# A two-phase attention and MLP kernel: joint state rows, a half-width query product and a new opening order in phase one, the first convolution tap moved ahead of a copy in phase two

## The chip, the cores and the metric

One NeuronCore of a Trainium2 chip runs the whole kernel as one launch. The metric is device time in microseconds, the median of several runs of the program. Engines are named as in the profile: PE is TensorE, DVE is VectorE, ACT is ScalarE, POOL is GpSimd, SP is SyncE, which issues the loads and stores.

## The reference

Three layers over 4 batches, 768 tokens and 8 heads of 48 elements (384 model columns):

```
f = sigmoid(f_logit)
for t: state = f[t][:, None] * state + outer(k[t], v[t]);  x[t] = q[t] @ state      # per batch and head
x = x + relu(layernorm(x) * g_ln @ w_ch1) @ w_ch2                                   # 384 -> 1536 -> 384
h = relu(x @ w_in);  c[s] = conv_w[0]*h[s-1] + conv_w[1]*h[s] + conv_w[2]*h[s+1]    # 384 -> 1024
out = (h * sigmoid(c)) @ w_out                                                      # 1024 -> 384
```

## The kernel before

**Two phases.** Phase one computes the recurrence and the first MLP for eight units of 384 tokens (half a batch), each of three chunks of 128 tokens, and writes the result to a scratch tensor x2d. Phase two computes the second MLP with its convolution for six tiles of 512 tokens. All large products are three matmuls each (high by high, low by high, high by low part), with high and low parts made by ACT and DVE.

**The recurrence** is a tree. K and Q of a unit lie as 128 partitions (two heads of 48 rows, each padded to 64) by chunk, head pair and token. `baseK` multiplies the even tokens of K by the gates of their odd neighbours, `baseQ` multiplies Q by its gates. At level n, `pT` multiplies neighbouring totals of the gates into the next table of totals, `pK` scales one half of the blocks of K by such a total, `pQ` the other half of the blocks of Q, all on DVE. `score` n on PE (96 small matmuls for a whole unit, 64 or 32 for a part) multiplies K by Q into two banks, and `mask` (levels 0 to 2, two halves each, DVE) or `copy` (levels 3 to 5, ACT) puts the scores into AT. `score` n waits for `pQ` n and for the mask or copy of level n-1; `pK` n+1 waits for `score` n. `pQ` 0 signals through prep_ready, and waits for base_ready, which `baseQ` gives.

**The chunks' ends.** `ktr` transposes K, `ktok` copies it (ACT), `kv` multiplies it by V; `sscale` (L891 to L899) scales the state by the chunk's total CHUNK, `st` (L901 to L909) adds kv's product. Both are two DVE instructions, one per head of the pair, of 48 partitions by 192: a head's state lies in its own rows and its own 48 of 96 columns, so that for the first unit one matmul of 128 rows serves two heads (`y_ahead`). `y` multiplies Q by the state and AT by V; `xadd`, `norm`, `pow` (POOL), `xn`, `xnt`, `xh`, `xl` make the normalised, transposed input of the MLP, and `up` g and `down` g (PE), `hhi` (ACT) and `hlo` (DVE) are the MLP in 12 groups of 128 columns.

**The order of the work** is written out by hand and the same list is walked by every engine, each taking its own steps. `START` covers the opening: the first unit in two parts (".a" is its first chunk, ".0" the two others as far as the tree goes), the tree and ends of unit 1, the tree of unit 2. It also holds the MLP's weights: `whi` and `wlo` (ACT) and `wsub` (PE, 3 matmuls of half a weight block) make high and low parts, and fifteen `warm` steps of two matmuls each are there for PE alone. The first `up` waits for `xl2.0` and for sixteen `wlo`. `PERIOD` is the order of units 1 to 5. SP has its own order, `LOADS`: the weight block n+4 (W4.0 and so on) waits for the `wsub` pair of block n, and the loads behind it wait with it: the gates of unit 1 (F0.1) stand behind W4, Q of unit 1 (Q0.1) behind W6, the gates of unit 2 (F0.2) behind W8.

**Phase two** walks 48 steps i in `turn_of`. In a turn PE does the up product of one group of the next tile (L1392 to L1394 on W3) and the down product of step i-3 (the same lines on W4). ACT does, in this order: `gate` of i-2 (copy to GHI, L1330), sigmoid of i-1 (L1323), the copy of the up product's new rows to HB (L1308), and the first tap of i (HB times CW to TB, L1317). DVE does the low part GLO of i-2 (L1382), the product of i-1 (L1377), and the second and third tap of i (L1368 twice), which wait for the first tap and for h_ready. The third tap of a tile reads the first new row of the next one, which is why h_ready is asked for a group of the next tile; the first tap reads the row to the left. `down` waits for GLO. In the last tile's stretch a turn with an up product is followed, five times, by one without.

## Time and profile before

| | us |
|---|---|
| median of 3 runs | 710.28 (706.78 to 712.21) |
| the profiled execution | 707.31 |
| its span, first to last instruction | 705.6 |
| PE busy in it | 683.2 (97%) |
| DVE busy in it | 510.1 (72%) |
| ACT busy in it | 300.9 (43%) |
| last `xl` of unit 0 ends, first `up` starts | 70.97, 71.02 |
| phase two's first up product starts | 498.67 |
| last matmul ends | 702.3 |

The span is counted from the first instruction; 1.7 us of the profiled execution lie around it. A timeline row gives start, duration, engine, line, operation, tiles and count, and in brackets the idle time of the engine ahead of it with what ended it. A row of stages gives the length of the stage, then busy time and instruction count of each engine, and the granted clock of PE.

### The profile page before, as it was taken

Reading aid. Unit: us, or ns where it says so; the run is one execution under the profiler, and the core shown is the slowest. Engines: PE = TensorE matmul, PEld = TensorE weight load, DVE = VectorE, ACT = ScalarE, POOL = GpSimd, SP = SyncE. Lnnn points to the kernel's source line nnn. Section 1 sums busy time; section 2 is a strip of 40 time slices with the busy share of each in tenths; the row PEclk is TensorE's granted clock in tenths of the full one; section 3 lists DMA queues with packets and bytes.
Section 4 is the critical chain, followed back from the end, with each engine's and each line's share of the span. In section 5 each row is a group of like instructions: output and inputs, shape, how many; then the busy total and the mean of one; then the engine's idle time right before and its main releaser. Section 6 shows DMA issues by size and latency. Waiting matters only on the chain.

```text
span 705.6 us, 20779 instructions
## 1 busy us (share of the span) xinstructions
PE 683.2 (97%) x9086; PEld 612.9 (87%) x9086; DVE 510.1 (72%) x958; ACT 300.9 (43%) x569; POOL 150.6 (21%) x173
## 2 busy tenths in 40 slices
PE   5898999999999999999999999999999999999996
PEld 4677989899999999999999999999878888888884
DVE  5998988689588778778868854435058676759885
ACT  3373721521521431341342242234257665757765
POOL 5112013333253145244224423300000000000000
PEclk9999999999999999999999999999999999999999
DMA  8534320423422432242242112054200112020102
GB/s 334 205 103 146 106 102 3 182 91 116 167 92 103 129 142 104 103 170 103 93 163 75 59 40 107 4 171 123 88 1 0 44 47 80 10 90 1 46 0 90
DMA packets 20490, 67.60 MB, mean 96 GB/s; under 512 B 1840, under 2 KB 7472, under 8 KB 20400
## 3 DMA queue, kind: packets, MB, share of 16 engines
q1 hardware_dynamic: 20400, 66.28, 26.9%
q8 instruction: 71, 1.16, 0.7%
q14 instruction: 19, 0.16, 0.1%
HBM read 56.83 MB, written 9.44 MB: 94 GB/s over the span
## 4 chain that ended last, share of the span: by engine, by line
PE 89%; DVE 6%; issue 2%; ACT 2%; DMA 1%; SPq 0%; DVEq 0%; ACTq 0%
PE bank L1146 15%; PE bank L1148 14%; PE bank L1147 14%; PE bank L1392 8%; PE bank L1394 8%; PE bank L1393 8%; PE bank L1039 7%; PE bank L1085 3%; PE bank L1079 2%; DVE TB L1368 2%; PE bank L1130 1%; PE bank L1055 1%; PE bank L1116 1%; PE bank L1031 1%; PE bank L1140 1%
## 5 line engine op out<-in xcount | busy, mean ns | idle before, releaser
L707 ACT ACTIVATE HHI<-bank 128x384 fp32r<-128x384 f32 x96 | 47.2, 492 | 172.0 <-PE bank L1148 171.9
L1146 PE MATMUL bank<-XH,W1H 128*128 128x384 f32 x288 | 100.3, 348 | 0.8 <-DVE XL L936 0.8
L1146 PE MATMUL bank<-HHI,W2H 128*128 128x384 f32 x288 | 99.0, 344 | 0.0
L1148 PE MATMUL bank<-HHI,W2L 128*128 128x384 f32 x288 | 96.6, 335 | 1.2 <-issue 1.2
L1147 PE MATMUL bank<-HLO,W2H 128*128 128x384 f32 x288 | 96.6, 336 | 0.6 <-issue 0.6
L1148 PE MATMUL bank<-XH,W1L 128*128 128x384 f32 x288 | 96.6, 335 | 0.0
L1147 PE MATMUL bank<-XL,W1H 128*128 128x384 f32 x288 | 96.5, 335 | 0.0
L1368 DVE SCALAR_TENSOR_TENSOR TB<-HB,CW,TB 128x512 f32<-128x512 f32 x96 | 72.2, 752 | 27.7 <-ACT TB L1317 26.0
L940 DVE SCALAR_TENSOR_TENSOR HLO<-bank,HHI 128x384 fp32r<-128x384 f32 x96 | 53.1, 555 | 50.6 <-ACT HHI L707 49.5
L1039 PEld LDWEIGHTS bank<-Q,K 48*64 48x64 f32 (+4 forms) x3840 | 53.2, 127 | 17.4 <-issue 17.3
L1039 PE MATMUL bank<-Q,K 48*64 48x32 f32 (+4 forms) x3840 | 58.2, 213 | 6.5 <-DVE AT L841 2.9
L802 DVE TENSOR_TENSOR K<-K,TOT 128x768 f32<-128x768 f32 (+2 forms) x54 | 46.8, 867 | 21.2 <-PE bank L1031 14.6
L1392 PE MATMUL bank<-GHI,W4H 128*128 128x512 f32 x144 | 56.7, 394 | 2.7 <-DVE GLO L1382 2.7
L1393 PE MATMUL bank<-XBL,W3H 128*128 128x512 f32 x144 | 57.1, 397 | 0.0
L1394 PE MATMUL bank<-XBH,W3L 128*128 128x512 f32 x144 | 57.1, 397 | 0.0
L1392 PE MATMUL bank<-XBH,W3H 128*128 128x512 f32 x144 | 57.1, 396 | 0.0
L1146 PEld LDWEIGHTS bank<-XH,W1H 128*128 128x128 f32 x288 | 54.0, 188 | 2.7 <-DVE XL L936 1.0
L1393 PE MATMUL bank<-GLO,W4H 128*128 128x512 f32 x144 | 56.1, 389 | 0.0
L1394 PE MATMUL bank<-GHI,W4L 128*128 128x512 f32 x144 | 56.0, 389 | 0.0
L1148 PEld LDWEIGHTS bank<-HHI,W2L 128*128 128x128 f32 x288 | 54.1, 188 | 1.5 <-issue 1.5
L1147 PEld LDWEIGHTS bank<-HLO,W2H 128*128 128x128 f32 x288 | 54.1, 188 | 0.9 <-issue 0.9
L1146 PEld LDWEIGHTS bank<-HHI,W2H 128*128 128x128 f32 x288 | 54.1, 188 | 0.5
(135 smaller groups left out, 1321.5 us busy)
## 6 DMA issues: line engine op xcount, KB each, us to landing
NEAR<-near SPq DMA_DIRECT2D x21, 960.0 KB, 4.8
K<-k SPq DMA_DIRECT2D x7, 768.0 KB, 5.9
F<-f SPq DMA_DIRECT2D x7, 768.0 KB, 7.2
...
```

What stands on the lines that cost most here:

```text
L707: nc.scalar.activation(HHI[:, g % RA], ub[g % 2][:, 0:T], ACT.Relu).then_inc(hh_ready, 1)
L802: tt(blocks(Kc, 1 << st, 0), blocks(Kc, 1 << st, 0), spread(p, st, 1), ALU.mult)
L940: nc.vector.scalar_tensor_tensor(out=HLO[:, g % RA], in0=ub[g % 2][:, 0:T], scalar=0.0, in1=HHI[:, g % RA].bitcast(F32), op0=ALU.max, op1= ...
L1039: ins = mm(scores[keys, par, at:at + QUARTER], K[u.par][rows, c, j, keys], right[:, :, 1, :], start=True, stop=True)
L1085: ins = mm(pair[0][half, par, D * j:D * j + D], AT[u.par][:, c, h, half], V[u.par][:, c, D * h:D * h + D], start=new and j == 0, stop=True ...
L1146: mm(dst, ah, bh, start=start, stop=False, **kw)
L1147: mm(dst, ah, bl, start=False, stop=False, **kw)
L1148: return mm(dst, al, bh, start=False, stop=stop, **kw)
L1368: nc.vector.scalar_tensor_tensor(out=row, in0=h_line(t, g, tap), scalar=CW[:, g, tap:tap + 1], in1=row, op0=ALU.mult, op1=ALU.add).then_in ...
L1392: mm(dst, ah, bh, start=start, stop=False, **kw)
L1393: mm(dst, ah, bl, start=False, stop=False, **kw)
L1394: return mm(dst, al, bh, start=False, stop=stop, **kw)
```

## The change

Four edits.

1. `START` is reordered, `PERIOD` has `pT0` ahead of `baseQ0`. The set of steps is the same.
2. `baseQ` multiplies only the even tokens of Q; `pQ` 0 multiplies the odd ones by the first table of totals (the product of both gates) in place of one gate, and base_ready is given by `pT` 0.
3. The state keeps the form with 96 columns only for chunks 0 and 1 of the first unit; elsewhere both heads lie in columns 0 to 47, and `sscale` and `st` are one instruction of 128 partitions by 192 each.
4. In phase two ACT does the first tap ahead of the copy of the new rows (`turn_of`), and DVE's wait for h_ready stands between its two taps instead of ahead of them.

```diff
--- before.py
+++ after.py
@@ -338,8 +338,8 @@
         TREE = ("gates", "even", "odd", "self", "baseK", "baseQ", "pT", "pK", "pQ", "score", "mask", "copy")
 
         PERIOD = steps("""
-            hlo0 up0 up1 xacc0 nsum0 xacc1 xacc2 ktr0 near0 sscale0 y0 hhi0 kv0 hlo1 hlo2 st0 baseK0 ktok0 up2
-            baseQ0 down0 up3 down1 hlo3 up4 down2 hhi1 pT0 pQ0 xadd0 norm0 hlo4 hlo5 up5 xn0 up6 nsum1 mask0 mask1
+            hlo0 up0 up1 xacc0 nsum0 xacc1 xacc2 ktr0 near0 sscale0 y0 hhi0 kv0 hlo1 hlo2 st0 baseK0 ktok0 up2 pT0
+            baseQ0 down0 up3 down1 hlo3 up4 down2 hhi1 pQ0 xadd0 norm0 hlo4 hlo5 up5 xn0 up6 nsum1 mask0 mask1
             score0 gates0 hhi2 neary0 gates1 hhi3 hlo6 pK1 pT1 pQ1 near1 xadd1 down3 down4 sscale1 ktr1 pow0 hhi4
             st1 norm1 pK2 pT2 pQ2 xl0 hlo7 hhi5 hhi6 neary1 mask2 y1 pow1 kv1 up7 ktok1 xh0 mask3 score1 hhi7 near2
             xnt0 up8 neary2 nsum2 down5 up9 mask4 mask5 sscale2 pow2 hlo8 pK3 hhi8 ktr2 score2 hhi9 hlo9 down6
@@ -373,33 +373,33 @@
             return [(steps(word.split(".")[0])[0], word.split(".")[1]) for word in text.split()]
 
         START = placed("""
-            even0.a gates1.a gates1.0 baseK0.a baseQ0.a odd0.a even0.0 warm0.0 baseK0.0 self0.a pT0.a pQ0.a
-            baseQ0.0 whi0.0 diag0.0 pT0.0 whi1.0 pQ0.0 odd0.0 wsub0.0 self0.0 score0.a pK1.a mask0.a wlo0.0 whi2.0
-            wlo1.0 wlo2.0 near0.1 pT1.a wsub1.0 pQ1.a mask1.a pK1.0 pT1.0 mask2.a gates0.1 wlo3.0 wlo4.0 warm1.0
-            warm2.0 pK2.a pT2.a score0.0 score1.a wsub2.0 wsub3.0 warm3.0 warm4.0 whi3.0 neary0.1 gates1.1 score1.0
-            mask0.0 score2.a wlo5.0 wsub4.0 whi4.0 wsub5.0 score2.0 wsub6.0 copy3.a copy3.0 warm5.0 score3.a
-            mask1.0 pQ1.0 score3.0 mask3.a copy4.a pQ2.a pK2.0 pT2.0 wlo6.0 copy4.0 mask4.a wlo7.0 whi5.0 warm6.0
-            score4.a wsub7.0 warm7.0 pK3.a mask2.0 pQ2.0 score4.0 wlo8.0 mask3.0 mask5.a copy5.a copy5.0 wlo9.0
-            pow0.0 wsub8.0 pT3.a pQ3.a pK3.0 ktok0.0 warm8.0 mask4.0 pT3.0 xadd0.0 pQ3.0 warm9.0 score5.a mask5.0
-            warm10.0 pK4.a warm11.0 score5.0 whi6.0 ktok1.0 wsub9.0 wlo10.0 wsub10.0 pow1.0 pT4.a pQ4.a baseK0.1
-            pK4.0 ktr0.0 y0.0 kv0.0 pT4.0 pQ4.0 pK5.a baseQ0.1 ktr1.0 score0.1 pT5.a pQ5.a pK5.0 pT5.0 pQ5.0 pK6.a
-            pT6.a wsub11.0 wsub12.0 warm12.0 warm13.0 pQ6.a pK6.0 ktr2.0 pT6.0 pT0.1 kv1.0 y1.0 pQ6.0 pQ0.1
-            azero0.2 wlo11.0 nsum0.1 st0.0 norm0.0 score1.1 mask0.1 mask1.1 sscale1.0 pK1.1 pT1.1 pQ1.1 st1.0 xn0.0
-            norm1.0 xadd1.0 wlo12.0 pK2.1 pT2.1 mask2.1 mask3.1 xn1.0 norm2.0 warm14.0 y2.0 xl0.0 xnt0.0 wsub13.0
-            pQ2.1 xn2.0 whi7.0 near1.1 wsub14.0 xadd2.0 xl1.0 ktok2.0 kv2.0 sscale2.0 st2.0 xh0.0 pow2.0 pK3.1
-            wlo13.0 wlo14.0 xh1.0 xnt1.0 xacc0.0 xh2.0 xl2.0 score2.1 mask4.1 pT3.1 pQ3.1 mask5.1 wlo15.0 wlv8.0
-            whi8.0 xnt2.0 wsub15.0 hlo0.0 hlo1.0 gates0.2 hhi0.0 xacc1.0 baseK0.2 pK4.1 pT4.1 pQ4.1 hlo2.0 whi9.0
...
+            baseK0.a even0.a odd0.a pT0.a baseQ0.a self0.a pQ0.a gates1.a gates1.0 even0.0 warm0.0 score0.a
+            baseK0.0 odd0.0 warm1.0 whi0.0 whi1.0 diag0.0 pT0.0 near0.1 pK1.a pT1.a wsub0.0 mask0.a wlo0.0 baseQ0.0
+            wsub1.0 pQ0.0 score0.0 self0.0 mask1.a pQ1.a warm2.0 mask0.0 mask1.0 score1.a warm3.0 wsub2.0 whi2.0
+            pK1.0 warm4.0 pT1.0 pQ1.0 score1.0 pK2.a score2.a mask2.a mask3.a pT2.a pQ2.a pK2.0 pT2.0 mask2.0
+            wsub3.0 mask3.0 warm5.0 wlo1.0 score2.0 gates0.1 pQ2.0 gates1.1 wsub4.0 wsub5.0 wlo2.0 score3.a
+            score3.0 pK3.a pT3.a pQ3.a warm6.0 score4.a mask4.a wlo3.0 wlo4.0 whi3.0 wsub6.0 mask4.0 mask5.0
+            score4.0 wsub7.0 pK3.0 pT3.0 mask5.a copy3.a pQ3.0 copy3.0 wlo5.0 whi4.0 pK4.a pT4.a warm7.0 pQ4.a
+            wsub8.0 baseK0.1 pK4.0 pK5.a pT4.0 wlo6.0 warm8.0 warm9.0 copy4.a score5.a pQ4.0 copy4.0 pT0.1 baseQ0.1
+            score5.0 pK5.0 pT5.0 wlo7.0 pT5.a pQ5.a warm10.0 pQ5.0 warm11.0 pK6.a pT6.a pK6.0 pQ6.a whi5.0 copy5.a
+            wsub9.0 pT6.0 wlo8.0 ktr0.0 pQ6.0 y0.0 pQ0.1 kv0.0 score0.1 copy5.0 wlo9.0 ktok0.0 whi6.0 wsub10.0
+            ktr1.0 nsum0.1 st0.0 neary0.1 xadd0.0 norm0.0 mask0.1 mask1.1 wsub11.0 ktok1.0 pow0.0 pK1.1 pT1.1
+            warm12.0 pQ1.1 ktr2.0 sscale1.0 st1.0 warm13.0 kv1.0 y1.0 score1.1 pow1.0 xn0.0 pow2.0 wlo10.0 wlo11.0
+            wsub12.0 wsub13.0 norm1.0 pK2.1 warm14.0 y2.0 xnt0.0 azero0.2 kv2.0 pT2.1 pQ2.1 xadd1.0 ktok2.0 xn1.0
+            gates0.2 gates1.2 wsub14.0 mask2.1 xnt1.0 mask3.1 xl0.0 wsub15.0 score2.1 norm2.0 sscale2.0 near1.1
+            st2.0 xl1.0 xn2.0 xacc0.0 xnt2.0 mask4.1 xl2.0 pK3.1 pT3.1 pow0.1 mask5.1 wlo12.0 whi7.0 wlo13.0
+            xadd2.0 xh0.0 wlo14.0 xh1.0 xh2.0 pQ3.1 baseK0.2 hlo0.0 pK4.1 pT4.1 wlo15.0 xacc1.0 up0.0 up1.0 pQ4.1
+            score3.1 pT0.2 hlo1.0 hhi0.0 wlv8.0 neary1.1 baseQ0.2 pK5.1 whi8.0 copy3.1 azero1.2 pT5.1 hhi1.0 pQ5.1
...
@@ -445,9 +445,17 @@
 
             return {"kv": bank[1], "xnt": bank[2]}[kind] if u.first else yb
 
-        def state(u, c):
-
-            return ST[(u.index * NC + c) % 2]
+        def split_state(u, c):
+
+            return u.first and c in (0, 1)
+
+        def state(u, c, par=None):
+
+            one = ST[(u.index * NC + c) % 2]
+            if par is None:
+                return one[:, :, 0:D]
+            at = D * par if split_state(u, c) else 0
+            return one[HALF * par:HALF * par + D, :, at:at + D]
 
         def stage(j):
             a = STAGE[j % NS]
@@ -764,7 +772,8 @@
                 dve.wait_ge(q_ahead if p.ahead else q_in[u.par], 16 if p.ahead else u.nth(16, 16))
                 if u.first:
                     dve.wait_ge(odd_done[p.ahead], 1)
-                tt(Q[u.par][:, p.chunks], Q[u.par][:, p.chunks], F[:, p.chunks], ALU.mult).then_inc(base_ready[p.ahead], 1)
+                Qc, Fc = flat(Q[u.par], p), flat(F, p)
+                tt(blocks(Qc, 1, 0), blocks(Qc, 1, 0), blocks(Fc, 1, 0), ALU.mult)
 
             def self_(p, _):
                 u = p.u
@@ -804,14 +813,16 @@
             def pT(p, st):
                 two = products(p, st).rearrange("p (n two) -> p n two", two=2)
                 to = CHUNK[p.u.par] if st == LEVELS else TOT[2 << st]
-                tt(to[:, p.chunks].rearrange("p c n -> p (c n)"), two[:, :, 0], two[:, :, 1], ALU.mult)
+                ins = tt(to[:, p.chunks].rearrange("p c n -> p (c n)"), two[:, :, 0], two[:, :, 1], ALU.mult)
+                if st == 0:
+                    ins.then_inc(base_ready[p.ahead], 1)
 
             def pQ(p, st):
                 if st == 0:
                     dve.wait_ge(base_ready[p.ahead], p.u.count(1, 1))
                 Qc = flat(Q[p.u.par], p)
-                tt(blocks(Qc, 1 << st, 1), blocks(Qc, 1 << st, 1), spread(p, st, 0), ALU.mult
-                   ).then_inc(prep_ready[p.ahead], 1)
+                by = spread(p, st, 0) if st else TOT[2][:, p.chunks].rearrange("p c n -> p (c n)").unsqueeze(2)
+                tt(blocks(Qc, 1 << st, 1), blocks(Qc, 1 << st, 1), by, ALU.mult).then_inc(prep_ready[p.ahead], 1)
 
             def mask(p, i):
                 st, g = divmod(i, 2)
@@ -889,23 +900,27 @@
                     dve.wait_ge(const_ready, 2)
                 dve.wait_ge(y_done, u.count(NC, c))
                 dve.wait_ge(st_ready, u.count(NC, c))
-                for par in range(2):
-                    rows, cols = slice(HALF * par, HALF * par + D), slice(D * par, D * par + D)
-                    to, of = state(u, c)[rows, :, cols], state(u, c - 1)[rows, :, cols]
-                    if c == 0 and u.half == 0:
-                        ins = nc.vector.memset(to, 0.0)
-                    else:
-                        ins = tt(to, of, CHUNK[u.par][rows, c, :].unsqueeze(2).broadcast_to([D, NP, D]), ALU.mult)
+                if c == 0 and u.half == 0:
+                    ins = nc.vector.memset(state(u, c), 0.0)
+                elif split_state(u, c - 1):
+                    for par in range(2):
+                        by = CHUNK[u.par][HALF * par:HALF * par + D, c, :].unsqueeze(2).broadcast_to([D, NP, D])
+                        ins = tt(state(u, c, par), state(u, c - 1, par), by, ALU.mult)
+                else:
+                    by = CHUNK[u.par][:, c, :].unsqueeze(2).broadcast_to([P, NP, D])
+                    ins = tt(state(u, c), state(u, c - 1), by, ALU.mult)
                 ins.then_inc(st_scaled, 1)
 
             def st_(u, c):
                 dve.wait_ge(kv_done, u.count(NC, c + 1))
                 dve.wait_ge(st_scaled, u.count(NC, c + 1))
-                for par in range(2):
-                    rows, cols = slice(HALF * par, HALF * par + D), slice(D * par, D * par + D)
-                    kvp = bank_of("kv", u)[rows, 0:NP * D].rearrange("p (j e) -> p j e", j=NP)
-                    st = state(u, c)[rows, :, cols]
-                    ins = tt(st, st, kvp, ALU.add)
+                kvp = bank_of("kv", u)[:, 0:NP * D].rearrange("p (j e) -> p j e", j=NP)
+                if split_state(u, c):
+                    for par in range(2):
+                        to = state(u, c, par)
+                        ins = tt(to, to, kvp[HALF * par:HALF * par + D], ALU.add)
+                else:
+                    ins = tt(state(u, c), state(u, c), kvp, ALU.add)
                 ins.then_inc(st_ready, 1)
 
             def norm(u, c):
@@ -1056,7 +1071,7 @@
                 ins.then_inc(ktr_done, 1)
 
             def y(u, c):
-                before, new = state(u, c - 1), c == 0 and u.half == 0
+                new = c == 0 and u.half == 0
                 if u.first and c == 0:
                     pe.wait_ge(copy_done[1], COPIED)
                 elif c == 0 or u.first and c == 1:
@@ -1070,13 +1085,13 @@
                 if not new:
                     pe.wait_ge(st_ready, u.count(NC, c))
                 if u.first:
-                    y_ahead(u, c, before, new)
+                    y_ahead(u, c, new)
                     return
                 for j in range(NP if not new else 0):
                     for par in range(2):
-                        rows, cols = slice(HALF * par, HALF * par + D), slice(D * par, D * par + D)
+                        rows = slice(HALF * par, HALF * par + D)
                         for half in (slice(0, HALF), slice(HALF, C)):
-                            mm(pair[0][half, par, D * j:D * j + D], Q[u.par][rows, c, j, half], before[rows, j, cols],
+                            mm(pair[0][half, par, D * j:D * j + D], Q[u.par][rows, c, j, half], state(u, c - 1, par)[:, j, :],
                                start=j == 0, stop=True, skip_group_check=True)
                 for j in range(NP):
                     for par in range(2):
@@ -1087,13 +1102,13 @@
                                      skip_group_check=True)
                 ins.then_inc(y_done, 1)
 
-            def y_ahead(u, c, before, new):
+            def y_ahead(u, c, new):
 
                 to = bank[0]
                 for j in range(NP):
                     if not new:
                         for half in (slice(0, HALF), slice(HALF, C)):
-                            mm(to[half, 2 * D * j:2 * D * (j + 1)], Q[u.par][:, c, j, half], before[:, j, :], start=True,
+                            mm(to[half, 2 * D * j:2 * D * (j + 1)], Q[u.par][:, c, j, half], ST[(c - 1) % 2][:, j, :], start=True,
                                stop=True, skip_group_check=True)
                     for h in (2 * j, 2 * j + 1):
                         for half in (slice(0, HALF), slice(HALF, C)):
@@ -1246,9 +1261,9 @@
             def turn_of(i, up):
                 behind("gate", i - 2)
                 behind("conv", i - 1)
+                behind("taps", i)
                 if up is not None:
                     do("up", *up)
-                behind("taps", i)
                 behind("down", i - LAG)
                 if 0 < i - LAG <= len(ORDER) and ORDER[i - LAG - 1][1] == G2 - 1:
                     do("evac", TILES[ORDER[i - LAG - 1][0]], 0)
@@ -1362,13 +1377,13 @@
                     zero()
                     dve.wait_ge(zero_ready, 1)
                 dve.wait_ge(tap0_ready, i + 1)
-                dve.wait_ge(h_ready, nth(t, G2, g + 1 + (G2 if t.open() else 0)))
                 row = t.flat(TB[:, i % RT])
                 for tap, done in ((1, tap1_ready), (2, conv_ready)):
                     nc.vector.scalar_tensor_tensor(out=row, in0=h_line(t, g, tap), scalar=CW[:, g, tap:tap + 1], in1=row,
                                                    op0=ALU.mult, op1=ALU.add).then_inc(done, 1)
                     if tap == 1:
                         dve.wait_ge(tap1_ready, i + 1)
+                        dve.wait_ge(h_ready, nth(t, G2, g + 1 + (G2 if t.open() else 0)))
 
             def conv(t, g):
                 i = place(t, g)
```

## Rows read from the trace of the kernel before

**Rows 1.** Stages of the span: length, then busy time (instructions) per engine, clock, DMA.

```profile
12.00:71.00 59.00, 52.19 (x1160) 40.86 (x1159) 54.84 (x133) 28.76 (x63) 11.31 (x12) 0.97 0.51 176
71.00:515.00 444.00, 441.40 (x7003) 419.19 (x7004) 309.92 (x615) 146.35 (x289) 130.84 (x138) 1.00 0.30 105
...
530.00:688.00 158.00, 158.00 (x688) 129.13 (x687) 121.28 (x177) 103.91 (x183) 0.00 (x0) 1.00 0.11 36
688.00:705.60 17.60, 12.05 (x48) 8.32 (x46) 10.33 (x16) 9.86 (x17) 0.00 (x0) 0.99 0.24 90
```

**Rows 2.** Timeline of DVE, first microseconds.

```profile
6.57 0.50 DVE L758 TENSOR_TENSOR K<-K,F 128x256 f32<-128x256 f32 x1 [2.03 <-PE bank L995]
...
11.49 0.69 DVE L758 TENSOR_TENSOR K<-K,F 128x512 f32<-128x512 f32 x1 [2.38 <-ACT F L656]
12.10 1.52 DVE L783 TENSOR_TENSOR AT<-bank,KTOK 64x256 f32<-64x256 f32 x4
...
14.38 1.23 DVE L767 TENSOR_TENSOR Q<-Q,F 128x1024 f32<-128x1024 f32 x1
```

**Rows 3.** Groups by line and shape: count, busy us, mean ns.

```profile
L767 DVE TENSOR_TENSOR Q<-Q,F 128x1536 f32<-128x1536 f32 x7 | 12.3, 1752 | 0.0
...
L758 DVE TENSOR_TENSOR K<-K,F 128x768 f32<-128x768 f32 x7 | 6.7, 959 | 0.6 <-DMA K<-k 0.5
...
L908 DVE TENSOR_TENSOR ST<-ST,bank 48x192 f32<-48x192 f32 x48 | 16.7, 349 | 1.2
```

**Rows 4.** Timeline of PE in the opening.

```profile
20.27 2.73 PE L1039 MATMUL bank<-Q,K 48*64 48x32 f32 x96
22.93 1.65 PE L974 MATMUL bank<-X,XN 128*128 128x384 f32 x2
...
44.25 0.74 PE L1031 MATMUL bank<-Q,K 48*64 48x64 f32 x32
...
45.85 0.81 PE L974 MATMUL bank<-X,XN 128*128 128x384 f32 x2
```

**Rows 5.** Timeline of SP: the load of Q for unit 1.

```profile
31.75 0.47 SPq L480 DMA_DIRECT2D Q<-q  x1
```

**Rows 6.** Timeline of PE, then of DVE, around the second unit's score 1.

```profile
56.61 1.51 PE L1039 MATMUL bank<-Q,K 48*60 48x32 f32 x94 [0.73 <-DVE Q L813]
59.65 0.29 PE L1039 MATMUL bank<-Q,K 48*60 48x32 f32 x2 [1.52 <-issue]
...
59.98 1.04 DVE L802 TENSOR_TENSOR K<-K,TOT 128x768 f32<-128x768 f32 x1 [1.37 <-PE bank L1039]
```

**Rows 7.** The DMA queues from 56 to 60 us: packets, MB, share.

```profile
q8 instruction: 1, 0.02, 1.5%
```

**Rows 8.** The stage behind it: length, PE, PEld, DVE, ACT, POOL, clock.

```profile
60.20:63.70 3.50, 3.50 (x51) 3.11 (x49) 3.47 (x7) 0.00 (x0) 2.67 (x3) 0.51 0.02 5
```

**Rows 9.** Timeline at phase two's first steps, ACT, then PE.

```profile
515.73 0.60 ACT L1308 ACTIVATE HB<-bank 128x512 f32<-128x512 f32 x1 [1.00 <-PE bank L1394]
517.92 0.60 ACT L1308 ACTIVATE HB<-bank 128x512 f32<-128x512 f32 x1 [1.59 <-PE bank L1394]
518.41 0.71 ACT L1317 ACTIVATE TB<-HB,CW 128x512 f32<-128x512 f32 x1
...
524.76 0.50 PE L1392 MATMUL bank<-GHI,W4H 128*128 128x512 f32 x1 [0.41 <-DVE GLO L1382]
```

**Rows 10.** Timeline near the end: ACT, then DVE, then PE.

```profile
675.02 0.63 ACT L1323 ACTIVATE TB<-TB 128x512 f32<-128x512 f32 x1 [1.09 <-DVE TB L1368]
676.35 0.60 ACT L1308 ACTIVATE HB<-bank 128x512 f32<-128x512 f32 x1 [0.69 <-PE bank L1394]
...
677.59 1.54 DVE L1368 SCALAR_TENSOR_TENSOR TB<-HB,CW,TB 128x512 f32<-128x512 f32 x2 [1.21 <-ACT TB L1317]
...
683.78 1.54 DVE L1368 SCALAR_TENSOR_TENSOR TB<-HB,CW,TB 128x512 f32<-128x512 f32 x2 [0.40 <-ACT TB L1317]
...
697.91 0.50 PE L1392 MATMUL bank<-GHI,W4H 128*128 128x512 f32 x1 [1.01 <-DVE GLO L1382]
```

More of the change, by code:

```diff
@@ L391, in phase_a @@
-            whi8.0 xnt2.0 wsub15.0 hlo0.0 hlo1.0 gates0.2 hhi0.0 xacc1.0 baseK0.2 pK4.1 pT4.1 pQ4.1 hlo2.0 whi9.0
-            up0.0 up1.0 score3.1 xacc2.0 down0.0 up2.0 down1.0 baseQ0.2 pK5.1 pT5.1 pQ5.1 hlo3.0 score4.1 wlv9.0
-            wlv10.0 whi10.0 pK6.1 gates1.2 pow0.1 up3.0 down2.0 pT6.1 pQ6.1 pT0.2 pQ0.2 score5.1 hhi1.0 up4.0
-            down3.0 ktr0.1 sscale0.1 hlo4.0 wlv11.0 y0.1 xadd0.1 norm0.1 kv0.1 up5.0 whi11.0 st0.1 copy3.1 nsum1.1
-            xn0.1 hlo5.0 hhi2.0 mask0.2 mask1.2 score0.2 up6.0 down4.0 ktr1.1 azero1.2 pK1.2 pT1.2 neary1.1 pow1.1
@@ L396, in phase_a @@
-            y1.1 pQ1.2 copy4.1 hhi3.0 xadd1.1 copy5.1 sscale1.1 st1.1 hhi4.0 kv1.1 up7.0 score1.2 down5.0 hlo6.0
-            mask2.2 mask3.2 hlo7.0 pK2.2 pT2.2 ktok0.1 pQ2.2 up8.0 norm1.1 mask4.2 hlo8.0 mask5.2 down6.0 pK3.2
-            nsum2.1 azero2.2 hhi5.0 hhi6.0 xnt0.1 hlo9.0 ktok1.1 score2.2 up9.0 down7.0 up10.0 y2.1 xl0.1 hhi7.0
-            hhi8.0 near2.1 xn1.1 xh0.1 hhi9.0 hhi10.0 xadd2.1 pT3.2 pQ3.2 ktok2.1 ktr2.1 down8.0 sscale2.1 norm2.1
-            st2.1 xh1.1 up11.0 kv2.1 hhi11.0 xn2.1 copy3.2 score3.2 pK4.2 copy4.2 hlo10.0 hlo11.0 neary2.1 xh2.1
@@ L401, in phase_a @@
-            pT4.2 pQ4.2 xl1.1 xout0.0 xout1.0 pK5.2 pT5.2 pQ5.2 xnt1.1 xl2.1 down9.0 down10.0 pow2.1 xout2.0
-            score4.2 xnt2.1 down11.0 pK6.2 pT6.2 pQ6.2 copy5.2 score5.2
+            baseK0.a even0.a odd0.a pT0.a baseQ0.a self0.a pQ0.a gates1.a gates1.0 even0.0 warm0.0 score0.a
+            baseK0.0 odd0.0 warm1.0 whi0.0 whi1.0 diag0.0 pT0.0 near0.1 pK1.a pT1.a wsub0.0 mask0.a wlo0.0 baseQ0.0
+            wsub1.0 pQ0.0 score0.0 self0.0 mask1.a pQ1.a warm2.0 mask0.0 mask1.0 score1.a warm3.0 wsub2.0 whi2.0
@@ new lines, in phase_a @@
+            gates0.2 gates1.2 wsub14.0 mask2.1 xnt1.0 mask3.1 xl0.0 wsub15.0 score2.1 norm2.0 sscale2.0 near1.1
+            st2.0 xl1.0 xn2.0 xacc0.0 xnt2.0 mask4.1 xl2.0 pK3.1 pT3.1 pow0.1 mask5.1 wlo12.0 whi7.0 wlo13.0
+            xadd2.0 xh0.0 wlo14.0 xh1.0 xh2.0 pQ3.1 baseK0.2 hlo0.0 pK4.1 pT4.1 wlo15.0 xacc1.0 up0.0 up1.0 pQ4.1
+            score3.1 pT0.2 hlo1.0 hhi0.0 wlv8.0 neary1.1 baseQ0.2 pK5.1 whi8.0 copy3.1 azero1.2 pT5.1 hhi1.0 pQ5.1
+            xacc2.0 down0.0 up2.0 hlo2.0 whi9.0 wlv9.0 score4.1 pK6.1 down1.0 up3.0 score5.1 pT6.1 pQ6.1 hhi2.0
@@ new lines, in phase_a @@
+            pQ0.2 azero2.2 wlv10.0 down2.0 up4.0 hlo3.0 copy4.1 copy5.1 xadd0.1 hlo4.0 pow1.1 nsum1.1 ktr0.1 y0.1
+            whi10.0 norm0.1 kv0.1 sscale0.1 st0.1 down3.0 score0.2 xn0.1 mask0.2 mask1.2 pK1.2 pT1.2 hlo5.0 hhi3.0
+            hhi4.0 wlv11.0 whi11.0 pQ1.2 up5.0 up6.0 ktr1.1 sscale1.1 down4.0 st1.1 y1.1 xadd1.1 ktok0.1 hhi5.0
+            kv1.1 hhi6.0 up7.0 xnt0.1 ktok1.1 score1.2 hlo6.0 hlo7.0 norm1.1 xl0.1 pK2.2 pT2.2 hhi7.0 xh0.1 mask2.2
+            down5.0 up8.0 near2.1 down6.0 mask3.2 ktr2.1 score2.2 hhi8.0 hhi9.0 pQ2.2 hlo8.0 up9.0 down7.0
@@ L403, in phase_a @@
+            sscale2.1 ktok2.1 up10.0 y2.1 copy3.2 mask4.2 mask5.2 kv2.1 down8.0 score3.2 nsum2.1 hhi10.0 hhi11.0
+            pK3.2 pT3.2 hlo9.0 xh1.1 pQ3.2 xh2.1 st2.1 xn1.1 xadd2.1 xnt1.1 norm2.1 up11.0 down9.0 pK4.2 pT4.2
+            pQ4.2 score4.2 copy4.2 xout0.0 neary2.1 xnt2.1 xl1.1 xn2.1 hlo10.0 pK5.2 down10.0 down11.0 hlo11.0
+            score5.2 pow2.1 xl2.1 pT5.2 xout1.0 pQ5.2 pK6.2 pT6.2 pQ6.2 xout2.0 copy5.2
             """)
```

## The prediction

> **What bounds the kernel now.** I read the stages of the span first, then the groups by shape, then the timelines of the places where PE stands idle. The stages show three kernels in one [rows 1]. From 71 to 515 us PE is busy 441.4 of 444.0 us, and from 530 to 688 us all 158.0: there only PE's own work counts, the matmuls are the same before and after, and what the change takes off DVE is hidden behind PE. From 12 to 71 us DVE is busy 54.84 of 59.0 us and PE 52.19 of 59.0: the opening ends when DVE has worked through its list up to `xl2.0`, with PE almost as full, fifteen warm steps included. And behind 688 us PE idles 17.60 - 12.05 = 5.55 us, 3.3 of them behind its last matmul (702.3 to 705.6, the copy out and the store). So there are two places to win: the opening, and the few waits at both ends of phase two.
>
> **Edit 2 and the order, in DVE's time.** Four terms shorten DVE's list up to `xl2.0`. (a) DVE idled 2.38 us ahead of 11.49, until ACT had the gates of the second part [rows 2]. The new order puts `pT0.a`, `self0.a` and `pQ0.a` there. They took from 12.10 to 14.38, so 2.28 us leave the busy stretch, and they fit: their scores and Q are ready when the row's idle time begins. (b) `baseQ` of half the columns. For the first unit's second part it took 1.23 us on 1024 columns [rows 2]; on 512 it takes what `baseK` takes on 512, 0.69: 0.54 us. For unit 1 it is 1.75 on 1536 columns against 0.96 on 768 [rows 3]: 0.79 us. (c) The joint state: 48 and 128 partitions cost the same as far as these rows go, because the price follows the columns; two instructions of 0.35 become one [rows 3]. Only `st2.0` gets it ahead of `xl2.0`: 0.35 us (units' states before it stay split). (d) The new list has half of a mask more and one `pK` less ahead of `xl2.0`: about +0.1. The sum is 2.28 + 0.54 + 0.79 + 0.35 - 0.1 = 3.9 us, the most that DVE's work alone gives.
>
> **What the order gives back.** DVE does not run free: `pK` of a level needs PE's scores, and PE's own list is nearly full. I followed both lists by hand with the durations of the rows. The new order of PE is `score0.a`, `odd0.0`, warm, two `wsub`, `score0.0`. It puts both `wsub` ahead of `score0.0`, which so starts at about 19.8 where the row has 20.27 [rows 4], though DVE has nothing left for it from about 20.1: DVE waits 1.7 us, and most of (a) is spent here. The next meeting that both lists share is `score5.0`, whose last 32 matmuls ran from 44.25 to 44.99 [rows 4]. Ahead of it the new list has the same nine `wsub` and the same scores, but two warm steps fewer (10 and 11 move behind it): four wide matmuls, which I put at 0.9 us from the pair at 45.85 (0.81 for two, with the drain of the last) [rows 4]. From there DVE leads again: `pT0.1` (0.96) is done already and `st2.0` is 0.35 shorter, against `pQ6.a` (0.4) and (d): 0.8 us. That is 1.7 us. DVE's wait of 1.37 us at 59.98 [rows 6] shrinks by 0.2 if PE's halt stays, since DVE arrives later, and goes if the halt goes. The opening is therefore worth 1.9 or 3.1 us, with 3.9 as its ceiling and, if the hand-walk has missed a wait, 0 as its floor. I take 2.4, the middle of the two that I derived.
>
> **The halt of PE.** After 94 of 96 small matmuls PE stood for 1.52 us for nothing that the profile shows, and one block of the instruction queue moved in these microseconds [rows 6, 7]. I read it as PE waiting for its next instructions, because nothing else separates two matmuls of one score. The new order has `kv1.0`, `y1.0` and `score1.1` in a row as the old one had, so I expect the halt again, perhaps elsewhere. The Trainium skill says of such fetches (Runtime: NRT & Kernel Launch, Instruction fetch mechanics) that they are hidden by the rate at which a sequencer issues; the 1.52 us do not look hidden. By that rule the halt would have another cause, bound to the old order, and the opening's term would be its upper value. Behind the halt, from 60.20 to 63.70, the granted clock was 0.51, 1.2 GHz [rows 8]: PE's work there took twice its time. In the new order `wsub12`, `wsub13` and a warm step stand behind `score1.1`, so I expect no such stretch; it is part of why 2.4 and not 1.9.
>
> **Loads.** SP's order is not edited, but W4, W5 and W6 wait for `wsub` pairs. The pair ahead of W6 now ends about 2 us later, so Q of unit 1 goes out at about 34.0, not 31.75 [rows 5], and lands about 5 later. The new `baseQ0.1` comes at about 39.6: hidden by some 0.5 us; each microsecond beyond costs one. ACT's new place for the gates of unit 2, ahead of `xadd2.0`, finds them landed.
>
> **Edits 1 to 3 behind 71 us.** Seven units at 0.79 for `baseQ` and 0.35 for each joint `sscale` and `st` take over 15 us off DVE, beside a PE that does not idle [rows 1]: 0. The products with the state are the same matmuls. `pT0` ahead of `baseQ0` costs nothing.
>
> **Edit 4, phase two's start.** The first tap of step 0 ran at 518.41, behind the copy of the new rows at 517.92, though ACT had been free since 516.33 [rows 9]. Now it runs from 516.3 to 517.0, DVE's first tap from 517.05, and its second waits for the copy (517.92 + 0.6) and ends at 519.3, 1.5 earlier than before. So GLO 0 is ready ahead of PE, whose wait of 0.41 and 0.1 of a slow first matmul go [rows 9]: 0.5 us. In the middle PE is full: 0, and the copy, now up to 0.7 later, has two turns of slack before its bank is wanted.
>
> **Edit 4, the end.** Behind 688 us every step waits for DVE, whose four operations on a step run without a gap: 1.54 for the taps [rows 10] and twice 0.69 [rows 2], 2.9 us, against PE's nine matmuls of 158.0 / 688 us each, 2.1 [rows 1]. So what DVE gains on the way there it keeps. At 675.65 ACT had done the sigmoid of step 40, but the copy had to wait for PE's product until 676.35, and the tap stood behind it: DVE idled 1.21 us [rows 10]. Now the tap is done by 676.3, DVE's first tap starts at 676.33, and the copy is ready (676.95) when that tap ends (677.08). The step is 1.25 earlier. In the next turn with a copy DVE idled 0.40 [rows 10]; now its second tap waits some 0.1 for the copy at 683.2, and ends at 683.95 against 685.32: 1.37 us, call it 1.4. It is carried to the last down products, where PE waited up to 1.01 [rows 10]. Ends: 0.4, if only the last of these waits goes, and 2.7, PE's waits behind 688 with the slow first matmuls. A loss is excluded while the copy comes before the second tap wants it; were it late in every turn, DVE would lose what it gained, not more.
>
> **Sum.** 2.4 + 0.5 + 1.4 = 4.3 us. The profiled execution would be 707.31 - 4.3 = 703.0. It lies 3 us below the median of the runs shown, which spread by 5.4 us; against the median of 710.28 the sum gives 706.0.
>
> **Rivals.**
> B: the opening gives nothing, PE's list being the bound in it; only 1.9 us of phase two remain: 708.4. For it: PE's 52.19 busy of 59 us. Against: the halt and the idle waits that DVE's lateness explains.
> C: a bigger gain. In the first 26 us PE's clock shows 1.0 in the stages, but a pair of wide matmuls takes 1.65 us at 22.93 and 0.81 at 45.85 [rows 4]: the first is the level of 1.2 GHz, the second 2.4. The durations halve at about 26 us, behind two `wsub` back to back. The new order has a warm step and two `wsub` back to back from about 15, so the level may rise at 19 or 20. Then `score0.0` ends 0.7 earlier and the first levels go faster: all of (a) to (d) counts, 3.9, with the halt's 1.4 gone 5.3, and 1.9 of phase two: 7.2, or 703.1. The Trainium skill (TensorE: Matmul & The Clock Gate, The HAM clock gate) says that the monitor runs free of the kernel's start, so the same order can come out either way in two runs; no row of one execution shows that.
> D, slower: the level rises later. The old list has `wsub2` and `wsub3` adjacent just where it rose; the new one sets a lone `wsub` between scores until two more at about 32. If it stays low until 36, at most ten microseconds of PE's work there double, small matmuls growing less than the wide pairs: 6 to 9 us more. Up to 4 of PE's 6.8 idle microseconds between 12 and 71 [rows 1] lie there and are filled first, and the 4.3 of the sum go: a loss of 0 to 1, 711.0. It decides once PE's growth is over 8.3 us.
> E: the edits change nothing visible, the gain lost in the spread of runs: within the forecast's range.
>
> **Chances.** The forecast with E 0.56, B 0.20, C 0.17, D 0.07. Faster or slower by over 1% (7.1 us, about what a measurement of this kernel can tell from no change) is under 703.2 or over 717.4. C reaches the first in most cases, and the forecast with a lucky spread in a few: 0.22. D hardly reaches the second: 0.04. The range goes from C's 7.2 plus 2 of spread to B plus 2: 701.0 to 710.5.
>
> **What would show it.** Right: DVE's idle ahead of 11.49 filled with `self0.a`; first `up` at 68 to 69.2 instead of 71.02; no stretch at clock 0.5 near 60; no wait of PE at the first down product; DVE's largest wait for a tap behind 655 us under 0.5; from the end of the last up product (682.5) to that of the last matmul (702.3) 18.4 instead of 19.8. Wrong: a first `up` at 70.5 or later, PE's wide pairs at 1.65 us still behind 27 us, a wait for Q near 39 us, or PE waiting for h_ready in phase two.

## The result, and the profile after

The changed kernel takes 702.91 us (median of 6 runs, 702.57 to 704.16) against 708.91 (6 runs) before: ratio 0.9912, interval 0.9893 to 0.9931, so 6.2 us or 0.88% faster. The forecast was 4.3 us, 0.6%, and its own 706.0 lies 3.1 us too high; 1.4 of these come from its starting point, 710.28, where the six runs before have 708.91. A second set of six runs gave 0.9929 (0.9903 to 0.9955). Two executions in the experiments below, one of "order and arithmetic" (the profiled one) and one of "order and joint state", took about 940 us at a mean clock of 0.66 and are in no figure, so the first of these kernels has no landmarks.

The profiled execution took 703.22 us, span 701.5. Its stages, in the columns of [rows 1]:

```profile
12.00:67.00 55.00, 47.88 (x1049) 37.01 (x1046) 47.17 (x114) 27.36 (x60) 7.41 (x8) 0.91 0.49 174
67.00:515.00 448.00, 446.44 (x7123) 423.44 (x7122) 294.41 (x588) 148.23 (x293) 131.95 (x142) 1.00 0.30 105
```

The timelines of PE give four landmarks, and with them where 4.1 us of span went:

| from, to | before | changed | difference |
|---|---|---|---|
| start, first up | 71.02 | 71.62 | +0.60 |
| first up, phase two's first up product | 427.65 | 425.15 | -2.50 |
| that, end of the last up product | 183.83 | 182.98 | -0.85 |
| that, end of the last matmul | 19.81 | 18.46 | -1.35 |

In this pair the opening gives nothing, phase two 2.2 us, and the largest term lies where the forecast has a zero. One pair of profiles is thin ground, since the opening comes out differently from run to run; the experiments therefore use the same landmarks in every profile.

The opening of the changed kernel, DVE, then SP, then PE:

```profile
9.64 1.53 DVE L792 TENSOR_TENSOR AT<-bank,KTOK 64x256 f32<-64x256 f32 x4
11.19 0.43 DVE L825 TENSOR_TENSOR Q<-Q,TOT 128x256 f32<-128x256 f32 x1
11.54 0.69 DVE L766 TENSOR_TENSOR K<-K,F 128x512 f32<-128x512 f32 x1
...
42.67 0.96 DVE L776 TENSOR_TENSOR Q<-Q,F 128x768 f32<-128x768 f32 x1 [1.93 <-DMA Q<-q]
...
36.41 0.48 SPq L488 DMA_DIRECT2D Q<-q  x1
...
19.53 1.14 PE L1054 MATMUL bank<-Q,K 48*64 48x32 f32 x64 [0.32 <-issue]
...
25.78 1.21 PE L1054 MATMUL bank<-Q,K 48*60 48x32 f32 x64 [1.97 <-DVE Q L825]
```

`self0.a` and `pQ0.a` fill the idle time that [rows 2] show ahead of 11.49, though DVE then waits 1.34 us for PE at 15.62. The score that was at 20.27 [rows 4] starts at 19.53. Then two things go wrong: PE waits 1.97 us for the next score's query, and Q of unit 1 goes out at 36.41, where [rows 5] have 31.75, so that DVE waits 1.93 us for it. The clock, by stages (the column ahead of the last two):

```profile
28.90:35.70 6.80, 6.31 (x74) 4.10 (x72) 6.00 (x20) 1.69 (x3) 0.00 (x0) 0.50 0.22 60
52.80:56.20 3.40, 3.40 (x11) 2.40 (x10) 3.35 (x7) 0.97 (x2) 0.79 (x2) 0.50 0.65 221
```

It rose to 2.4 GHz at 18.6 us (the wide pair at 17.83 takes 1.21, the one at 22.48 takes 0.81), fell to 1.2 GHz behind the waits at 25.8 and 27.7, and once more behind a halt of PE at 51. The stretch near 60 [rows 8] is gone, two others came. This is one execution; the second profile of the same kernel, below, has no stretch at 1.2 GHz behind the rise.

Phase two's first step and its end, ACT, DVE, then PE; compare [rows 9, 10]:

```profile
514.33 0.71 ACT L1332 ACTIVATE TB<-HB,CW 128x512 f32<-128x512 f32 x1
516.02 0.60 ACT L1323 ACTIVATE HB<-bank 128x512 f32<-128x512 f32 x1 [0.97 <-PE bank L1409]
...
516.73 0.75 DVE L1382 SCALAR_TENSOR_TENSOR TB<-HB,CW,TB 128x512 f32<-128x512 f32 x1 [0.82 <-ACT HB L1323]
...
674.30 0.75 DVE L1382 SCALAR_TENSOR_TENSOR TB<-HB,CW,TB 128x512 f32<-128x512 f32 x1 [1.32 <-ACT HB L1323]
...
690.46 0.50 PE L1407 MATMUL bank<-GHI,W4H 128*128 128x512 f32 x1 [0.49 <-DVE GLO L1397]
693.83 0.50 PE L1407 MATMUL bank<-GHI,W4H 128*128 128x512 f32 x1 [1.01 <-DVE GLO L1397]
```

The tap now runs ahead of the copy, DVE waits between its taps, and of PE's four waits in the last stretch (0.21, 0.52, 0.52 and 1.01 us before) two remain. None is left at the first down product.

### The profile page after: what moved, and what is told of

Its sections match the earlier page's. It is cut to its first block, busy times and chain, and to the rows that moved or that the text cites. A ratio compares the mean times of both kernels' runs of the same rounds, so it can differ in the third digit from the quotient of the medians.

```text
span 701.5 us, 20737 instructions
## 1 busy us (share of the span) xinstructions
PE 681.0 (97%) x9086; PEld 612.3 (87%) x9086; DVE 485.0 (69%) x915; ACT 300.9 (43%) x569; POOL 147.8 (21%) x173
## 4 chain that ended last, share of the span: by engine, by line
PE 91%; DVE 5%; DMA 2%; issue 1%; ACT 1%; SPq 0%; DVEq 0%; ACTq 0%
PE bank L1161 15%; PE bank L1163 14%; PE bank L1162 14%; PE bank L1407 9%; PE bank L1408 9%; PE bank L1409 9%; PE bank L1054 7%; PE bank L1100 3%; PE bank L1094 2%; DMA Q<-q 2%; PE bank L1070 1%; PE bank L1145 1%; PE bank L989 1%; PE bank L1131 1%; PE bank L1155 1%
## 5 line engine op out<-in xcount | busy, mean ns | idle before, releaser
L1161 PE MATMUL bank<-HHI,W2H 128*128 128x384 f32 x288 | 99.4, 345 | 0.0
L825 DVE TENSOR_TENSOR Q<-Q,TOT 128x768 f32<-128x768 f32 (+2 forms) x63 | 56.5, 902 | 0.2
L1162 PEld LDWEIGHTS bank<-XL,W1H 128*128 128x128 f32 x288 | 54.1, 188 | 0.0
```

Source lines behind the costliest of these rows:

```text
L825: tt(blocks(Qc, 1 << st, 1), blocks(Qc, 1 << st, 1), by, ALU.mult).then_inc(prep_ready[p.ahead], 1)
L1161: mm(dst, ah, bh, start=start, stop=False, **kw)
L1162: mm(dst, ah, bl, start=False, stop=False, **kw)
```

## The experiments

Each kernel's times are compared with the kernel before on the same chip. "Middle" is the stretch from the first up to phase two's first up product, in the one profiled execution. That execution can lie far from the median of its set: order only was profiled at 707.59 us (median 711.53), the changed kernel again at 700.78 (median 704.45), each the fastest of its set.

**The kernel before again, and the three parts.** Nothing is changed in the first. The second has only edit 4. The third has only the two lists (edit 1). The fourth has edits 2 and 3 with the old lists. The cut between second and others:

```diff
-                if up is not None:
-                    do("up", *up)
                 behind("taps", i)
+                if up is not None:
+                    do("up", *up)
```

> The kernel before once more, unchanged. Its profiled execution had 2.5 us of halts of PE inside matmul groups between 71 and 500 us, the changed kernel's had none there. Theory A (the halts fall on a kernel by chance): from the first up to phase two's first up product takes anything from 425.1 to 427.7 us in this execution, with halts at other places or none, and the times spread as before. Theory B (the halts belong to the old order or arithmetic): the same halts near 104, 130 and 406 us, and 427.6 us again. Ratio 1.000 in both.

> Only the edit of phase two is made. Both theories: from phase two's first up product to the end of the last 183.0 us instead of 183.8, from there to the last matmul 18.4 instead of 19.8, so 2.2 us off, ratio 0.9969, and no change in the opening. If phase two's edit were worth what the forecast said for it, 1.9 us, the ratio is 0.9973.

> Only the new order of the opening and of a period is made; the query product has its full width, the state is split everywhere, phase two is the old one. Theory A: the opening is a wash (first up at 71 to 73, as DVE has 1.3 us more of query product and waits for Q as well), ratio 0.998 to 1.003. Theory B, if the order removes the halts of PE: 2 to 4 us off, ratio 0.994 to 0.997.

> Only the half-width query product and the joint state are made, under the old order and the old phase two. By the forecast's terms b and c the first up comes 1.3 to 1.7 us earlier than 71.02, then nothing: ratio 0.998. If less work on DVE also takes halts or waits out of the middle of phase one (theory B by the arithmetic), 3 to 4 us off, ratio 0.995. If PE's own list bounds the opening, ratio 1.000.

| | ratio (95%) | first up | middle | phase two's rest |
|---|---|---|---|---|
| before again | 0.9999 (0.9986 to 1.0012) | 73.28 | 429.08 | 183.81 + 19.82 |
| phase two only | 0.9956 (0.9937 to 0.9975) | 72.70 | 428.04 | 182.98 + 18.45 |
| order only | 1.0022 (1.0005 to 1.0039) | 69.90 | 429.07 | 183.83 + 19.80 |
| arithmetic only | 1.0006 (0.9989 to 1.0023) | 71.90 | 431.01 | 183.83 + 19.80 |

Phase two's edit is worth 2.2 us in the landmarks, and its times (3.1 us, interval 1.8 to 4.5) agree. Its place is shown. The order alone loses a little, the arithmetic alone shows nothing, yet together with phase two they make 0.9912. So the parts don't add up. Of the two theories on the middle, A fell at once: two of the three halts are no chance. PE in the kernel before again:

```profile
104.87 1.18 PE L1039 MATMUL bank<-Q,K 48*60 48x32 f32 x69
107.08 0.62 PE L1039 MATMUL bank<-Q,K 48*60 48x32 f32 x27 [1.03 <-issue]
...
131.90 0.34 PE L1147 MATMUL bank<-HLO,W2H 128*128 128x384 f32 x1
133.09 0.45 PE L1148 MATMUL bank<-HHI,W2L 128*128 128x384 f32 x1 [0.86 <-issue]
```

In the kernel before the same two stood at 104.52 (0.71 us) and 130.85 (1.18), and behind the same matmul, the 69th of 96 and the same one of a down group. The phase-two-only and arithmetic-only kernels have them there too (0.99 and 0.63; 1.94 and 0.46). The third, near 406, did not come again, so nothing ties it to the list. The halt near 60 of [rows 6] is bound as well: it stands behind the 94th of 96 matmuls in all of these profiles (1.52, 1.79, 1.52 and 1.80 us).

The arithmetic-only kernel shows what such a halt can cost beyond its own length:

```profile
106.57 1.01 PE L1054 MATMUL bank<-Q,K 48*60 48x32 f32 x27 [1.94 <-issue]
```

The same 27 matmuls take 0.62 us in the kernel before again. Behind this halt the granted clock was 0.50 until 112 us, and PE's busy time in the middle is 427.93 us against 425.07 in the kernel before. So 2.9 of the 431.01 are slower work, on top of 3.1 of waits; a gain of the arithmetic of that size would not show in this execution.

The order-only kernel has neither of the two, but new waits of PE for DVE in their place:

```profile
83.18 0.98 PE L1031 MATMUL bank<-Q,K 48*64 48x64 f32 x48 [0.78 <-DVE Q L813]
103.48 0.52 PE L1130 MATMUL bank<-ID,XN 128*128 128x128 f32 x3 [1.06 <-DVE ST L908]
```

**Which arithmetic takes these waits away.** All have the new order; phase two is the old one but in the first.

```diff
 def split_state(u, c):
-    return u.first and c in (0, 1)
+    return True                       # half query only
```

For the joint state only, `baseQ` multiplies all of Q by F again, signals base_ready itself, and `pQ` 0 multiplies by one gate.

> The changed kernel once more. Theory S (the order removes PE's halts near 106 and 131 us, which the old order showed in each of its profiled executions, and the arithmetic removes the waits for VectorE that the order alone brings): 425 to 426 us from the first up to phase two's first up product, no halt of PE between 71 and 500, ratio 0.991. Theory C (the profiled execution of the changed kernel had luck): halts of 0.5 us or more somewhere in that stretch, 427 us or more.

> The changed kernel with phase two as before. Theory S: 0.9956 by the quotient of the whole (0.9912) and phase two alone (0.9956), though the order alone measured 1.0022 and the arithmetic alone 1.0006. If the parts simply add up, 1.003.

> The new order with the joint state, the query product at full width (every token of Q by its gate, base_ready from it), phase two as before. In the order-only kernel PE waited for VectorE 0.78 us at 83 (a query product) and 1.06 us at 103 (the state). Theory S: the wait for the state goes, the one for the query stays, 427 to 428 us from first up to phase two, ratio 0.999 to 1.001. If the width of the query product is all that matters: as order only, 1.002.

> The new order with the half-width query product, the state split everywhere, phase two as before. The half width takes 0.8 us per unit off VectorE, of which three units lie ahead of 103 us, the joint state only 0.35 per instruction. Theory S: most of the synergy is here, 425.5 to 427 us from first up to phase two, ratio 0.996 to 0.998. If the state matters as much: 0.999 to 1.001.

| | ratio (95%) | first up | middle |
|---|---|---|---|
| changed kernel again | 0.9929 (0.9903 to 0.9955) | 68.67 | 425.64 |
| order and arithmetic | 0.9944 (0.9924 to 0.9964) | – | – |
| order and joint state | 0.9968 (0.9944 to 0.9992) | 72.57 | 426.29 |
| order and half query | 0.9982 (0.9964 to 1.0000) | 71.11 | 428.77 |

Order and arithmetic together give 0.56% where the sum of the parts would be a loss of 0.3%: the synergy stands, outside all intervals. I had bet on the half query; in the middle the joint state does more. With it alone the wait at 103 is gone and 0.77 us ahead of a query at 85.86 remain; with the half query alone the wait for the query is gone and the 1.06 us for the state are back. The times don't separate the two, their intervals overlap. In these executions the middle is 424 to 426 us plus PE's waits of over 0.3 us in it: 427.65 with 2.5, 429.08 with 3.7, 425.15 with 0.7, 429.07 with 3.5. The one exception is the arithmetic-only kernel with its stretch at half clock.

**Loads, Q and the clock.**

```diff
# gates of unit 3 late, on the kernel before
-            F0.2 N1.1 W9.0 W10.0 Q0.2 W11.0 K0.2 V0.2 N2.1 F0.3 K0.3 N0.2 Q0.3 
+            F0.2 N1.1 W9.0 W10.0 Q0.2 W11.0 K0.2 V0.2 N2.1 K0.3 F0.3 N0.2 Q0.3 
# Q early, on the changed kernel
-            ... W5.0 W6.0 Q0.1 W7.0 ...
+            ... W5.0 Q0.1 W6.0 W7.0 ...
# and, for the third, in START
-            pK1.0 warm4.0 pT1.0 pQ1.0 score1.0 pK2.a score2.a ...
+            pK1.0 warm4.0 warm15.0 warm16.0 warm17.0 pT1.0 pQ1.0 score1.0 pK2.a warm18.0 score2.a ...
```

> The kernel before with one load moved: the gates of unit 3, which went out at 98.8 us together with the next NEAR block, go out behind unit 3's K at about 122.6. Theory H (PE halts where a block of instructions has to come while bulk loads fill the queues): the halt near 106 us (0.7 to 1.9 us in four executions of the old order) is gone or under 0.3 us, the one near 131 stays or grows. Rival (the halt comes with the dense small matmuls of the place in PE's list, whatever is loaded): 0.7 us or more near 106 again. Time: ratio 0.998 to 1.001.

> The changed kernel with Q of unit 1 loaded ahead of weight block 6 instead of behind it. Where it came late VectorE waited 1.93 us for it at 42.7. Theory Q (that wait is on the opening's path when it happens): no wait of VectorE for a load behind 30 us, first up 0.5 to 1.5 us earlier than the changed kernel's 68.7 to 71.6, ratio 0.989 to 0.991. Rival (PE's list and clock set the opening): same time as the changed kernel, 0.9912 to 0.993.

> As the kernel with the early Q, and four more warm steps (two wide matmuls each, whose result nothing reads) where PE waited 2.0 us ahead of one score and 0.75 us ahead of the next. Theory W (the fall of the granted clock near 29 us follows these waits): the clock stays at 1.00 from its rise near 19 us to 45 at least, and the first up comes 1 to 2 us earlier than without; ratio 0.986 to 0.989. Rival (the steps delay PE by what they take, or the clock falls all the same): ratio 0.990 to 0.993.

| | ratio (95%) | first up | middle |
|---|---|---|---|
| gates late | 0.9995 (0.9972 to 1.0017) | 72.73 | 426.21 |
| Q early | 0.9926 (0.9898 to 0.9955) | 70.46 | 428.20 |
| Q early, warm steps | 0.9934 (0.9903 to 0.9965) | 73.20 | 427.18 |

With the gates late the halt near 106 stood behind the same matmul with 0.67 us, the one near 131 with 0.58, the one near 60 with 1.49. Theory H fell in its simple form; how long a halt is may still depend on loads. With Q early DVE's wait for Q was gone and no time was won. So that wait was not what set the opening, and theory Q fell too; but this profile also stood at half clock from 28.9 to 38.4, so the wait's own price is not shown. With the warm steps the wait ahead of the first of the two scores went from 1.83 (Q early alone) to 0.98 us and the one ahead of the second was gone, but PE then stood 1.12 and 1.24 us ahead of two later scores. The clock stayed up until 38.4 and not until 45 as theory W had it, fell again near 60, and the first up came later, not earlier. The profiled execution then had a halt of 1.75 us at 131.85, which no kernel with the new order had before.

These middles matter for the account. One moved load brought the old order down to 426.21, and another took the changed kernel up to 428.20: with one profile each, 2 us of middle can come or go without the order.

**The position in PE's list.** Two kernels get 72 tiny matmuls ahead of PE's first step, where it waits for loads anyhow; in the third, warm steps 10 to 13 of the list are taken out to make up for the four that came in.

```diff
+            def tiny(_, i):
+                pe.wait_ge(still_ready, 1)
+                for _ in range(72):
+                    mm(bank[2][0:32, 0:32], HLO[0:48, 0, 0:32], HLO[0:48, 0, 0:32], start=True, stop=True)
```

> The kernel before with 72 tiny matmuls (48 rows, 32 columns, result read by nothing) ahead of PE's first step, where PE waits for the first loads; they shift all later PE instructions by 144 places. Position theory: the halts behind matmul 69 of 96 of the score near 106 us, and behind the matmul near 131, are gone or stand 72 matmuls earlier, the stretch from first up to phase two comes down from 427.7 to 429.1 toward 426, ratio 0.996 to 0.999 if no new halt takes their place. Rival (loads or the order at these times): halts near 106 and 131 as before, 0.6 to 1.9 us each, ratio 1.000.

> The changed kernel with the same 72 tiny matmuls. Position theory: its lucky positions are lost, halts of 0.5 us or more somewhere between 71 and 140 us are likely, 426.5 us or more from first up to phase two, ratio 0.992 to 0.996. Rival (the order itself keeps PE from halting): no halts, 425.2 to 425.6, ratio 0.991.

> The kernel with the early Q and the four additional warm steps, but with warm steps 10 to 13, which came later, taken out: behind score 1 of unit 1 PE's list stands where it stood in the changed kernel. Position theory: the halt of 1.75 us near 131 is gone, 425 to 426 us from first up to phase two, ratio 0.988 to 0.991. Rival (the halt is chance): it comes or not, unrelated, ratio 0.992.

| | ratio (95%) | first up | middle | halts of PE, 71 to 140 us |
|---|---|---|---|---|
| before, shifted | 0.9981 (0.9960 to 1.0002) | 71.63 | 428.28 | 0.46 at 132.2 |
| changed, shifted | 0.9954 (0.9927 to 0.9981) | 70.47 | 427.77 | 0.61 at 109.0, 1.30 at 126.8 |
| warm steps moved | 0.9919 (0.9888 to 0.9949) | 72.03 | 427.13 | none |

```profile
103.22 1.52 PE L1045 MATMUL bank<-Q,K 48*60 48x32 f32 x96
```

That is the shifted old kernel's score near 104: all 96 in one piece. So is its score near 60, which had the halt of 1.5 to 1.8 us in all five profiles of the unshifted old order:

```profile
58.81 1.52 PE L1045 MATMUL bank<-Q,K 48*60 48x32 f32 x96 [0.73 <-DVE Q L814]
```

It halts 1.88 us at 14.98 instead, where none of the five has a halt. The changed kernel, shifted:

```profile
124.96 0.57 PE L1060 MATMUL bank<-Q,K 48*32 48x32 f32 x42
126.83 0.66 PE L1060 MATMUL bank<-Q,K 48*32 48x32 f32 x54 [1.30 <-issue]
```

Behind the 72 matmuls only the place of each instruction in PE's list was changed, and the old kernel lost its halts at 60 and 106 while the changed one got two. The position theory holds for where the halts come and go. What it is worth in time is less clear. The shifted old kernel measured 0.2% less, with an interval that reaches 1; its middle did not shorten (428.28), as it has four waits for DVE of 0.46 to 0.75 us where the kernel before had none over 0.3 in its first profile and two in its second. Its clock changed too: eight of its twelve runs have a mean of 0.997 or more, and none of the 27 runs of the kernel before beside it. The changed one lost some 2 to 3 us by the ratios, with intervals that overlap. The moved warm steps took the halt of 1.75 us away, as the theory has it, but not the 425 to 426 us of middle that it promised.

The mean clock of the single runs of the last kernel falls in two groups: five runs at 0.997 or more took 700.5 to 702.5 us, five at 0.992 or 0.993 took 705.6 to 707.4. The kernel with Q early and the warm steps splits the same way, six runs at 0.997 or more with 701.2 to 704.9 us and six at 0.990 to 0.993 with 707.0 to 710.7. The plain changed kernel had no clock of 0.997 or more in its first six runs and two in its second six (700.78 and 705.02 us). So stretches at 1.2 GHz go with some 5 us in these two kernels; that they are the whole difference is read from the clock and not tested. The medians stay where they were. No version beat the changed kernel beyond the intervals.

## Why the prediction missed its size, point by point

**The failed step** is "Edits 1 to 3 behind 71 us ... beside a PE that does not idle: 0". [Rows 1] already had 2.6 us of idle PE there, and I called that stage full. The middle measured 427.65, 429.08 and 428.04 us with the old order and arithmetic, 425.15 and 425.64 in the changed kernel: 2.9 us on average. With the kernels in which one load, some warm steps or the place in the list was moved, the old side averages 427.9 over five profiles and the changed side 426.9 over six: 1.0 us. So the zero was wrong, and its true size lies somewhere between. By the times, order and arithmetic together gave 4.0 us (2.6 to 5.4), where the forecast had 2.4 for both. The runs showed what the zero left out. The old order has two halts in the middle bound to a place in PE's list; the new order has other places. And in the new order DVE would have made PE wait instead: in the order-only kernel DVE was busy all 3.3 us from 80.0 to 83.3 and 5.32 of the 5.50 us from 98.0 to 103.5, and PE waited 0.78 and 1.06 us at their ends. The half query took the first wait away, the joint state the second. Less work on DVE was worth something exactly where PE looked full.

**The opening, 2.4.** The first up came at 71.02, 73.28, 72.70 and (gates late) 72.73 in the old opening, at 71.62 and 68.67 in the changed kernel: 2.3 on average, with a spread of 3 us within one program. That 2.3 stands beside the forecast's 2.4 is in part luck: the 68.67 is from the fastest run of its set, and with the shifted and edited kernels (71.63; 70.46, 73.20, 70.47, 72.03) the difference is 1.2. The way to it holds only in part. The filling of the idle time ahead of 11.49, the place of `score0.0` (19.53 for 19.8) and the return of a halt (0.84 us at 51.1 in the first profile, 1.35 at 58.5 in the second) came as written. DVE's wait of 1.7 us for `score0.0` did not: it waited 1.34 us at 15.62 instead, ahead of the second part's query product. The risk that I had priced, Q going out late, did come, 2.4 us later than I had put it, but cost nothing that a run could show. "No such stretch" at half clock was right for the place near 60 and wrong for the opening: in the first profile two others came, in the second none. Three of the signs that I had named for being wrong came in the first profile: a first up behind 70.5, a wide pair at 1.65 us at 32.49, and the wait for Q.

**Phase two's start, 0.5**, measured 0.85. From start to start of PE's matmuls, GLO's wait and the slow matmuls behind it make 0.67, not 0.5; the other 0.17 are PE's up product at 521.98, which I had not looked at. In the old kernel it starts as the copy of the step before ends.

**Phase two's end, 1.4**, measured 1.35. The size is right, the way to it not quite. I had DVE find the copy ready at the first of the two steps and wait 0.1 us for it at the second; it waited 1.32 us at 674.30 and 0.52 at 680.49. DVE was already 1.3 us ahead a turn earlier, and could keep that much and no more, because the second tap can't end ahead of the copy. So the sign "DVE's largest wait for a tap under 0.5" held for the tap, and the wait had moved to the copy.

**Rivals.** B's price, 708.4, is out, though its opening that gives nothing is what the first pair of profiles shows (+0.60). D's loss did not come. C's mechanism came: in the first profile the clock rose at 18.6 us but fell again at 28.9, with nothing won in the opening; in the second it rose and stayed, with the first up at 68.67. The measured 702.91 lies beside C's 703.1 all the same, which is chance, since the first profile has the gain in the middle. The old order has no rise time of its own: two of its five profiles (the kernel before again, arithmetic only) rose near 21 us, three near 26, and the two early ones fell back to 0.50 behind a wait of PE of 2.3 and 2.4 us. That the rise differs from run to run agrees with the Trainium skill (TensorE: Matmul & The Clock Gate, The HAM clock gate), by which the monitor runs free of the kernel. The fetch that the Trainium skill (Runtime: NRT & Kernel Launch, Instruction fetch mechanics) calls hidden is not hidden here if fetches are what these halts are: 0.5 to 2.0 us each. That they are tied to the list's position is shown; that a fetch is behind them is argued, from one block of the instruction queue beside the halt [rows 6, 7].

**Open:** how much of the 6.2 us is the opening and how much the middle, since one profile stands for each set of runs; and why arithmetic under the old order gives nothing over twelve runs. Its profile lost 2.9 us to the clock behind the halt at 106.57, and four of its runs have the same mean clock of 0.988; whether that holds for all of them no run shows.
